# Four low weight parts, three weight requests and two scatter-side low parts moved in the gap before the second expert layer

### What is the reference?

```python
# attention: B, H, S, D = 2, 8, 768, 64; 16 clusters; a query sees only the keys of its own cluster
x = attn_out.transpose(0, 2, 1, 3).reshape(1536, 512)

# first mixture (moe): N, D, E, F = 1536, 512, 8, 1024, two experts for each row
for e in range(E):
    for k in range(2):
        mask = top2[:, k] == e
        h = np.maximum(x[mask] @ w1[e], 0.0)
        out[mask] += top2_w[mask, k, None] * (h @ w2[e])

# second mixture (moe2): one expert for each row, at most 384 rows for each expert
expert_idx = np.argmax(x @ w_gate, axis=1)
...   # the first 384 rows of each expert are kept, in order
h = np.maximum(np.einsum('ecd,edf->ecf', disp, w1), 0.0)
y = np.einsum('ecf,efd->ecd', h, w2)
out[i] = gate_w[i] * y[expert_idx[i], pos[i]]   # for kept rows; zero for others
```

### Which lines change?

- GpSimd makes the low parts of pieces 4 to 7 of expert 0 of the second mixture behind all late gathers, and no longer between the early and the late gathers.
- ScalarE no longer requests raw pieces 0 to 2 of expert 1 while it makes the last high parts of expert 0 (`loads=False`). It requests one each behind row tiles 8, 9 and 10. A request waits until the slot's low part is made.
- The high part of piece 0 of expert 1 is made behind the row tiles, together with piece 1, and no longer behind tile 7.
- Of the low parts of expert 1, pieces 0 and 1 stay ahead of the gathers of the first sorted tiles; piece 2 is made behind those gathers and piece 3 behind the first three scatters.

```diff
--- before.py
+++ after.py
@@ -921,7 +921,6 @@
                     gp.sem_inc(passed, 1)
                     for t in range(NT):
                         gather_results(gp, 0, t, x_tiles[:, t, :]).then_inc(gathered[t], 16)
-                    low_parts(1, 0, 0, PIECES // 2, PIECES)
                     for g in range(GROUPS):
                         group = range(g * NT // 3, (g + 1) * NT // 3)
                         evens, odds_of = (gp.value_load(reach[0:1, 2 * g + c:2 * g + c + 1], min_val=0,
@@ -941,7 +940,8 @@
                     for t in range(EARLY, NT):
                         need(gp, combined, t - AHEAD + 1)
                         gather_results(gp, 1, t, late_rows[t % AHEAD]).then_inc(gathered_late[t], 16)
-                    low_parts(1, 1, 1, 0, PIECES // 2)
+                    low_parts(1, 0, 0, PIECES // 2, PIECES)
+                    low_parts(1, 1, 1, 0, 2)
 
                 gp.wait_ge(z.x_stored, 16 * (NT if s else 3))
                 gp.wait_ge(zero_stored, 16 * BLANKS)
@@ -977,8 +977,11 @@
                     for e in range(2, E):
                         low_parts(0, e, e)
                 else:
+                    low_parts(1, 1, 1, 2, 3)
                     gp.wait_ge(z.slots_ready, 1)
                     for p in range(4):
+                        if p == 1:
+                            low_parts(1, 1, 1, 3, PIECES // 2)
                         if p == 2:
                             gp.wait_ge(own_stored, 16)
                             for t in range(FIRSTS[s]):
@@ -1094,7 +1097,7 @@
                 need(act, w_low, PIECES * (E * s + e) + p - RING + 1)
                 act.dma_start(dst, src).then_inc(raw_landed[slot], 16)
 
-            def high_parts(s, e, like, ahead, free=None, middle=None, start=0, end=PIECES):
+            def high_parts(s, e, like, ahead, free=None, middle=None, start=0, end=PIECES, loads=True):
 
 
 
@@ -1110,7 +1113,7 @@
                                    ACT.Copy).then_inc(w_high, 1)
                     if p + 3 < PIECES:
                         load_piece(s, e, p + 3)
-                    elif ahead is not None:
+                    elif ahead is not None and loads:
                         load_piece(*ahead, p + 3 - PIECES)
 
             def let_go(z, tiles):
@@ -1156,7 +1159,7 @@
                     act.wait_ge(gates_ready, 1)
                     for t in range(NT):
                         if t == NT // 2:
-                            high_parts(1, 0, 0, (1, 1), free=units_done(upto, whole), start=PIECES // 2)
+                            high_parts(1, 0, 0, (1, 1), free=units_done(upto, whole), start=PIECES // 2, loads=False)
                         act.wait_ge(gathered[t], 16)
                         act.activation(x_tiles[:, t, :], x_tiles[:, t, :], ACT.Copy,
                                        scale=gates[:, 0, t:t + 1]).then_inc(scaled_early, 1)
@@ -1172,8 +1175,8 @@
                         act.activation(hi, bank(3 * (t % 2), DM), ACT.Copy).then_inc(z.x_copied, 1)
                         if t > 1:
                             copy_logits(t - 2)
-                        if t == EARLY - 1:
-                            high_parts(1, 1, 1, (1, 2), free=all_units, end=1)
+                        if t >= EARLY and t < EARLY + 3:
+                            load_piece(1, 1, t - EARLY)
                     copy_logits(NT - 2)
                     copy_logits(NT - 1)
 
@@ -1181,7 +1184,7 @@
                         act.wait_ge(st[1].exp_in, 1)
                         act.activation(temp(1), temp(0), ACT.Exp).then_inc(st[1].exp_out, 1)
 
-                    high_parts(1, 1, 1, (1, 2), free=all_units, start=1, end=2)
+                    high_parts(1, 1, 1, (1, 2), free=all_units, end=2)
                     gate_terms()
                     high_parts(1, 1, 1, (1, 2), free=all_units, start=2)
                 act.wait_ge(z.meta_ready, 1)
```

### What does the profiler show before the change?

The page is one execution under the profiler, slowest core; times in us unless marked ns, Lnnn a source line. Parts: engine busy times, 40 slices in busy tenths (PEclk is TensorE's granted clock), DMA queues, the critical chain, the costliest instruction groups (busy, mean ns, idle before and its releaser), DMA issues.

```text
span 896.2 us, 15380 instructions
## 1 busy us (share of the span) xinstructions
PE 819.3 (91%) x4591; PEld 693.7 (77%) x4592; DVE 509.4 (57%) x959; ACT 367.9 (41%) x622; POOL 556.5 (62%) x373
## 2 busy tenths in 40 slices
PE   4899999999998299999999999999972999999994
PEld 4688888888887197979888888979752788888883
DVE  5888888888885763524343433434375354444451
ACT  2877877887785221312121111112433043442110
POOL 7676476576540688936363544446855798997474
PEclk9999999999999589999999999999986899999998
DMA  7863853753796577745454453435784676785332
GB/s 158 257 176 96 246 182 83 232 187 88 285 416 209 178 262 242 248 131 172 133 169 136 148 160 114 151 113 164 239 279 141 141 242 206 240 249 188 117 105 105
DMA packets 79031, 165.61 MB, mean 185 GB/s; under 512 B 27981, under 2 KB 28749, under 8 KB 77967
## 3 DMA queue, kind: packets, MB, share of 16 engines
q1 hardware_dynamic: 45822, 76.97, 27.9%
q10 hardware_dynamic: 26192, 65.54, 22.8%
q0 software_dynamic: 6976, 22.57, 7.8%
HBM read 107.00 MB, written 58.05 MB: 184 GB/s over the span
## 4 chain that ended last, share of the span: by engine, by line
PE 83%; DVE 5%; issue 4%; ACT 2%; DMA 2%; POOL 1%; SPq 0%; POOLq 0%; ACTq 0%; DVEq 0%
PE banks L1680 6%; PE banks L1682 6%; PE banks L1644 6%; PE banks L1681 6%; PE banks L1642 6%; PE banks L1643 6%; PE banks L1445 6%; PE banks L1625 6%; PE banks L1626 5%; PE banks L1627 5%; PE banks L1467 4%; PE banks L1468 4%; PE banks L1436 3%; PE banks L1437 3%; PE banks L1413 3%
## 5 line engine op out<-in xcount | busy, mean ns | idle before, releaser
L898 POOL TENSOR_TENSOR arena<-raw_ring,arena 128x1024 fp32r<-128x1024 f32 x124 | 293.5, 2401 | 192.5 <-ACT arena L1109 192.0
L1109 ACT ACTIVATE arena<-raw_ring 128x1024 fp32r<-128x1024 f32 x128 | 133.5, 1058 | 379.8 <-POOL arena L898 152.3
L1279 DVE TENSOR_TENSOR arena<-banks,arena 128x384 fp32r<-128x384 f32 x192 | 99.1, 543 | 20.4 <-ACT arena L1038 20.4
L1642 PE MATMUL banks<-arena 128*104 128x512 f32 x256 | 102.6, 401 | 0.0
L1273 DVE TENSOR_REDUCE top<-banks 128x1 f32<-128x768 f32 x96 | 91.1, 949 | 19.7 <-PE banks L1437 19.0
L1680 PE MATMUL banks<-arena,split 128*128 x240 | 97.3, 406 | 4.7 <-DVE split L602 2.7
L1038 ACT ACTIVATE arena<-banks 128x384 fp32r<-128x384 f32 x192 | 84.9, 488 | 40.0 <-PE banks L1445 38.5
L1643 PE MATMUL banks<-arena 128*104 128x512 f32 x256 | 100.5, 392 | 0.0
L1682 PE MATMUL banks<-arena,split 128*128 x240 | 94.9, 395 | 0.0
L1681 PE MATMUL banks<-arena,split 128*128 x240 | 94.5, 394 | 0.0
L563 DVE COPY tokens_and_shared<-banks 104x512 f32<-104x512 f32 x32 | 22.1, 691 | 126.8 <-PE banks L1644 126.8
(11 more groups left out here) (220 smaller groups left out, 1552.1 us busy)
## 6 DMA issues: line engine op xcount, KB each, us to landing
raw_ring<-in_moe_w ACTq DMA_DIRECT2D x125, 512.0 KB, 4.1
rows_by_slot<-arena SPq DMA_DIRECT2D x14, 960.0 KB
results_by_slot<-arena SPq DMA_DIRECT2D x11, 832.0 KB
raw_ring<-in_q SPq DMA_DIRECT2D x40, 192.0 KB, 3.6
raw_ring<-in_k SPq DMA_DIRECT2D x40, 192.0 KB, 4.0
results_by_slot<-tokens_and_shared SPq DMA_DIRECT2D x32, 208.0 KB
rows_by_slot<-arena SPq DMA_DIRECT2D x5, 1028.0 KB
tokens_and_shared<-rows_by_slot SPq DMA_DIRECT2D x24, 208.0 KB
```

The source lines that it names most:

```text
L898: gp.tensor_tensor(arena[:, lo:lo + PIECE], ring[:, slot * PIECE:(slot + 1) * PIECE], arena[:, hi:hi + PIECE].bitcast(F32), ALU.subtract). ...
L1109: act.activation(arena[:, hi:hi + PIECE], ring[:, slot * PIECE:(slot + 1) * PIECE], ACT.Copy).then_inc(w_high, 1)
L1642: pe.matmul(o, h_hi, hi, start=(f == 0), stop=False)
```

### How long did it take before?

| | |
|---|---|
| time, median of 3 runs | 900.58 us (899.29 to 901.19) |
| the profiled execution | 898.0 us, span 896.2 us |
| mean granted TensorE clock | 0.963 |
| PE / PEld busy | 819.3 us (91%) / 693.7 us (77%) |
| POOL busy | 556.5 us (62%) |
| DVE busy | 509.4 us (57%) |
| ACT busy | 367.9 us (41%) |
| low parts, L898 POOL, 124 times | 293.5 us, 2401 ns each |
| high parts, L1109 ACT, 128 times | 133.5 us, 1058 ns each |
| raw pieces, 512 KB each, 125 requests on ScalarE's queue | 4.1 us median from issue to landing |

### What happened to the run time?

Slower: a run takes 0.94% more time than it did.

The changed kernel takes 908.23 us (907.40 to 908.88) against 899.93 us before, measured beside it; the ratio is 1.0094 (95% interval 1.0072 to 1.0116), 8.3 us slower. It lies outside the predicted range.

The account below looks back on a forecast made before the run. Between the mixtures, a relay of stores, gathers, twelve row tiles and routing, not the weights, was taken as the bound. Terms: -1.3 us ahead of routing, 0 to +1 behind; forecast -1 us, 899.6 us, range 895.8 to 903.0.

Parts of the forecast that it names:

- The low parts at their old place: Between the mixtures, the four removed low parts end only 0.3 us after a store; moving them frees about 0.3 us.
- the stores freed from the requests: Three raw pieces no longer share DMA engines with the stores; next stores and gathers may come some 1 us earlier.
- In their new place the low parts fill 6.15 us of idle GpSimd and cost nothing: Behind the last gather, low parts fill GpSimd's 6.15 us idle, running to about 672; the busy matmul engine sets the pace.
- The three requests of raw weights: Behind row tiles 8, 9 and 10, the requests should find their slots free and cost nothing.
- The spread ends the scatters 2.2 us later: Two low parts among the scatters add 4.8 us less 2.65 us waited; scatters end some 2.2 us later, about 716.
- roughly 2 us of slack for tile 3: Tile 3's load waits for the scatters and is transposed at 723.92, which leaves roughly 2 us.
- The strongest way to the slower side: Late scatters hold up tile 3, later weights tile 1's second product: together 3 us, nothing gained before, giving 903.5 us.

### Why was the prediction wrong, and what cost 8 us?

**The main cause.** Between the two expert layers VectorE combines two sets of gathered rows with one instruction a tile, which reads both from SBUF; TensorE then works on the sum (the row tiles). The change put four weight subtractions of GpSimd (they make the low parts of the weights), 9.2 us back to back and called a train below, where the combines of tiles 7 to 11 were still to come. The combine of tile 7 was then recorded as busy for 9.82 us instead of 0.75, TensorE waited 10.49 us for what followed from it, and the kernel took 908.23 us instead of 899.93. With the subtractions put back to their old place and all else left as changed, no combine was long and the kernel took 897.67 us. With the same subtractions and one operand of the combines moved to PSUM, the combines took 0.75 us beside them and the kernel took 901.67 us. The rest of the change gains 1.7 us by itself, so the train costs some 10 us against it; the moved operand gives back 6.3 of these, and where the other 4 us go is not shown.

Eight kernels put the size of it side by side. "Excess" is the time of all combines above 0.75 us each in the profiled execution; "stretch" is the time there from the last copy of results to the picked indices that end the routing; the last column is the median less that of the kernel before, measured beside each:

| kernel | subtractions beside the combines | excess of the combines, us | stretch, us | time less before, us |
|---|---|---|---|---|
| before | one alone | 0.6 | 37.03 | |
| as changed | four, back to back | 9.1 | 44.94 | +8.3 |
| as changed, low parts not spread among scatters | four, back to back | 7.7 | 44.25 | +7.2 |
| as changed, train doubled | eight, back to back | 18.4 | 54.11 | +16.1 |
| as changed, train with gaps | four, a pause between two | 6.8 | 42.16 | +5.0 |
| as changed, operand in PSUM | four, back to back | 0 | 39.12 | +2.0 |
| as changed, train behind all combines | none | 0 | 37.28 | -0.8 |
| as changed, train at its old place | none | 0 | 36.21 | -1.7 |

(Excess: 9.82 - 0.75 = 9.1; 8.47 - 0.75 = 7.7; 19.11 - 0.75 = 18.4; 3.07 + 3 x 2.24 - 4 x 0.75 = 6.8.)

The Trainium skill has a rule for this. "SBUF — State Buffer", section "Who interferes with whom", says that a VectorE instruction with two SBUF inputs contends with a GpSimd instruction that reads SBUF, and that one with at most one SBUF input, outside certain fast modes, does not. By that rule the combine waits for the subtraction and the combine from PSUM doesn't, and the traces agree: 9.82 us and 0.75 us. The page has the loser wait until the first one finishes; here it waited for all four, and for all eight, since no pause lay between them.

**Point by point.**

- *The low parts at their old place were worth little.* Right. The forecast was 0.3 us for them, because a store landed just before they ended, and about 1 us for the stores freed from the requests. With the requests (and one high part of ScalarE) moved and the low parts at their old place the kernel took 897.80 us, ratio 0.9982 (0.9965 to 0.9998), 1.9 us less than the kernel beside it; that the stores are the reason is not shown. Moving the low parts as well never went below that: behind all combines it gave 898.87 us.
- *In their new place the low parts fill 6.15 us of idle GpSimd and cost nothing, since the matmul engine is busy all the time there and sets the pace.* This is the step that failed. GpSimd's idle time was taken for free time. What VectorE did in it, and from where it read, was not looked at. The matmul engine set the pace only as long as combines fed it: from 670 to 675 us of the changed kernel it did nothing. The sum should have had a term of up to the length of the train, 4 x 2.4 = 9.6 us; it measured 9.1 us on the combine and 8.3 us in the kernel's time.
- *The three requests of raw weights cost nothing behind tiles 8 to 10.* Right: ScalarE waited for no slot there, and the kernel in which only they and the one high part moved even gained 1.9 us (897.80 us against 899.71).
- *The spread ends the scatters 2.2 us later, at a cost of 0 to 1 us.* Right in size: 28.1 us from the picked indices to the last scatter against 25.9. VectorE then waited 5.68 us for the scatters in the changed kernel, but from the picked indices to the end of the span nothing was lost (207.9 us against 208.3). The forecast left roughly 2 us of slack for tile 3; its load does start 2.2 us later behind the picked indices (30.0 us against 27.8), and the matmul engine did not wait for it. With the spread and without the late train the kernel took 897.67 us, without both 897.80 us.
- *The strongest way to the slower side* was named as the scatters and expert 1's weights, 903.5 us. The matmul engine did not wait for the scatters and only once, 0.7 us, for low parts of the weights. The result came from a cause that was not on the list, and the range ended at 903.0 us.

The trace of before had the sign. Its DVE timeline (start us, us), beside the single low part that GpSimd makes from 668.27 to 670.63 us:

```profile
669.24 0.69 DVE L375 TENSOR_TENSOR split<-banks,split 128x512 fp32r<-128x512 f32 x1 [0.87 <-ACT split L1172]
669.85 1.33 DVE L1384 SCALAR_TENSOR_TENSOR tokens_and_shared<-tokens_and_shared,gates 128x512 f32<-128x512 f32 x1
```

Both instructions run while GpSimd subtracts. The first reads PSUM and one SBUF operand and takes its usual 0.69 us. The second is a combine, two SBUF operands; it takes 1.33 us instead of 0.74 and ends 0.55 us after GpSimd's instruction. One row that is off its group's median, read against what the other engines did, would have priced the change.

What stays open: why the moved requests gain close to 2 us, or whether the high part that ScalarE makes later with them does. A single execution of either kernel varies by several microseconds, and the granted clock in the row tiles was 0.50 in some traces and 1.00 in others. The median of twelve executions against 29 of the kernel before shows the gain, just clear of the noise; one trace can't place it.

### What carries over to other kernels?

Idle time of GpSimd was not free here, because VectorE ran instructions beside it that read two SBUF operands. Before work is moved onto GpSimd, list the VectorE instructions of that stretch with their operands, and look for one whose time is off its group's median. If both must run together, give the VectorE instruction a PSUM operand, or let GpSimd wait between its instructions so that the stall is one instruction long and not the whole train; here the first brought the kernel from 908.23 to 901.67 us, the second to 904.45. Best of all was not to put them side by side (897.67 us).

### What did the runs show of the hardware?

- The combine's wait for GpSimd is recorded as busy time. In the changed kernel VectorE shows 5.00 us busy of 5.00 with one instruction, and the chain of waits calls the stretch "issue". A busy engine was a blocked one.
- VectorE did not get its turn between GpSimd instructions that followed back to back: 9.82 us through four, 19.11 us through eight, although in the second case the combine was recorded as started 0.15 us ahead of the train. A pause of 0.18 us let it in.
- It seems to work the other way too. GpSimd issues the gathers, at 0.95 us each, and most of those that start while a combine runs are longer. The timeline of POOL (start us, us) with only the requests and the one high part moved:

```profile
652.09 0.94 POOL L363 DMA_INDIRECT tokens_and_shared<-results_by_slot,slot_i  x1 [1.21 <-issue]
653.34 2.81 POOL L363 DMA_INDIRECT tokens_and_shared<-results_by_slot,slot_i  x1 [0.30 <-issue]
656.46 1.16 POOL L363 DMA_INDIRECT tokens_and_shared<-results_by_slot,slot_i  x1 [0.30 <-issue]
...
659.18 1.36 POOL L363 DMA_INDIRECT tokens_and_shared<-results_by_slot,slot_i  x1 [0.30 <-issue]
```

The timeline of DVE, its combines:

```profile
653.27 2.07 DVE L1384 SCALAR_TENSOR_TENSOR tokens_and_shared<-tokens_and_shared,gates 128x512 f32<-128x512 f32 x3
...
656.06 0.74 DVE L1384 SCALAR_TENSOR_TENSOR tokens_and_shared<-tokens_and_shared,gates 128x512 f32<-128x512 f32 x1
...
658.98 0.74 DVE L1384 SCALAR_TENSOR_TENSOR tokens_and_shared<-tokens_and_shared,gates 128x512 f32<-128x512 f32 x1
```

The issues of 653.34, 656.46 and 659.18 end at 656.15, 657.62 and 660.54 us, each 0.81 to 0.82 us after the end of a combine (655.34, 656.80, 659.72). These three are 1.86, 0.21 and 0.41 us over the usual 0.95. In all eleven traces every issue of a late gather that took over 1 us ends 0.81 to 0.83 us after the end of a combine. But three issues that were recorded as started within 0.03 us of a combine's start (in the kernel with products in the waits of the routing) took 0.94 to 0.95 us, so overlap alone does not do it. No kernel here took the waits away, so what they cost is not shown. "SBUF — State Buffer" of the Trainium skill, in the same section, infers that a two-operand `tensor_tensor` on VectorE leaves the making of descriptors alone; for the combine, a `scalar_tensor_tensor`, and these gathers the traces show longer issues. The gathers also read their indices (`slot_i`) from SBUF; whether it is that read which waits was not tried.

- With products put into TensorE's waits of the routing the granted clock was 0.89 when the first tile of the second layer came (0.50 without them), and its transposes took 0.66 us instead of 1.12. TensorE then stood idle for 1.78 us while the tile was split, and its first products ran at 0.50 again. The kernel took 897.92 us against 897.80 us without.
